# First token group of the final layer gathered during the last expert tile, with that tile's rows added from SBUF

## What was changed

For each token of the first group, the slot numbers are compared with the first row of the last block (`last_from`). GpSimd gathers the group's rows during the last tile, from all blocks but the last; a token whose row lies in the last block gets row 0 with weight 0. VectorE marks, for each token, its row in the last block (`last_hot`), TensorE turns the marks, and after the tile multiplies them with the tile's rows in `y_sb`; VectorE adds that with the gate. Groups 1 to 5 are gathered as before.

```diff
@@ gpsimd
+            def gather_results(g, source, index, column):
+                for t in range(2):
+                    for n, y in ((0, y1), (1, y2)):
+                        at = column(t, n)
+                        pool.indirect_dma_start(
+                            out=y[:, t, :], out_offset=None, in_=source,
+                            in_offset=bass.IndirectOffsetOnAxis(ap=index[:, at:at + 1], axis=0)
+                            ).then_inc(s_gat[t], 16)
...
                     pool.wait_ge(s_yst, 16 * k)
                     pool.sem_inc(s_yfree, 1)
+                if k == TILES - 1:
+
+                    pool.wait_ge(s_safe, 1)
+                    gather_results(0, moe_dram[0:ROWS - P, :], safe_at, lambda t, n: 2 * n + t)
...
             pool.wait_ge(s_yst, 16 * TILES)
-            for g in range(GROUPS):
-                if g >= 1:
-                    pool.wait_ge(s_comb, 2 * g)
-                    pool.wait_ge(s_fxp, 2 * g)
-                for t in range(2):
-                    for n, y in ((0, y1), (TT, y2)):
-                        pool.indirect_dma_start(
-                            out=y[:, t, :], out_offset=None, in_=moe_dram,
-                            in_offset=bass.IndirectOffsetOnAxis(ap=slots[:, n + 2 * g + t:n + 2 * g + t + 1], axis=0)
-                            ).then_inc(s_gat[t], 16)
+            for g in range(1, GROUPS):
+                pool.wait_ge(s_comb, 2 * g)
+                pool.wait_ge(s_fxp, 2 * g)
+                gather_results(g, moe_dram, slots, lambda t, n: TT * n + 2 * g + t)
@@ tensor, in small(), ahead of the second layer
+                if not after:
+                    pe.wait_ge(s_lhot, 2)
+                    for t in range(2):
+                        mm = pe.transpose(xp_bank(0)[:, t * P:(t + 1) * P], last_hot[:, t, :], ident)
+                    mm.then_inc(s_lsp, 1)
                 second_layer(k, 1, lambda c: h + c // 2 + 1 + 2)
@@ tensor, after the last tile
+            pe.wait_ge(s_lsel, 1)
+            pe.wait_ge(s_ya, TILES + 1)
+            for t in range(2):
+                pe.matmul(rows_bank(t), last_sel[:, t, :], y_sb[:, 0, :], start=True, stop=True).then_inc(s_lyp, 1)
@@ scalar, in small()
                 if last:
+                    act.wait_ge(s_lsp, 1)
+                    act.copy(last_sel[:], xp_bank(0)[:, 0:RT].rearrange("p (t r) -> p t r", t=2)).then_inc(s_lsel, 1)
 
                     for i in (1, 2):
                         ffn_high(i, 0)
@@ vector
             unit(UNITS - 1, 1)
+            own = slots[:].rearrange("p (n t) -> p n t", n=2)[:, :, 0:2]
+            last_from = float((RUNS - 1) * P)
+            step(dve.tensor_copy(first_slot[:], own))
+            step(dve.tensor_scalar(in_last[:], first_slot[:], last_from, None, ALU.is_ge))
+            step(dve.tensor_scalar(not_last[:], first_slot[:], last_from, None, ALU.is_lt))
+            step(dve.tensor_tensor(safe_slot[:], first_slot[:], not_last[:], ALU.mult))
+            dve.tensor_copy(safe_at[:].rearrange("p (n t) -> p n t", n=2), safe_slot[:]).then_inc(s_safe, 1)
+            step(dve.tensor_tensor(last_row[:], first_slot[:, 0], first_slot[:, 1], ALU.max))
+            step(dve.tensor_scalar(last_row[:], last_row[:], -last_from, None, ALU.add))
+            for t in range(2):
+                dve.tensor_scalar(last_hot[:, t, :], row_no, last_row[:, t:t + 1], None,
+                                  ALU.is_equal).then_inc(s_lhot, 1)
+            for n, gate in enumerate((gate1, gate2)):
+                step(dve.tensor_tensor(first_gate[:, n], gate[:, 0:2], not_last[:, n], ALU.mult))
+                step(dve.tensor_tensor(last_gates[:, n], gate[:, 0:2], in_last[:, n], ALU.mult))
+            step(dve.tensor_tensor(last_gate[:], last_gates[:, 0], last_gates[:, 1], ALU.add))
             small(3 * UNITS, 10 * UNITS, 0)
+            def combine_first():
+                for t in range(2):
+                    dve.wait_ge(s_gat[t], 32)
+                    dve.tensor_scalar(y1[:, t, :], y1[:, t, :], first_gate[:, 0, t:t + 1], None,
+                                      ALU.mult).then_inc(s_comb1, 1)
+                    dve.wait_ge(s_comb1, t + 1)
+                    step(dve.scalar_tensor_tensor(y1[:, t, :], y2[:, t, :], first_gate[:, 1, t:t + 1],
+                                                  y1[:, t, :], ALU.mult, ALU.add))
+                for t in range(2):
+                    dve.wait_ge(s_lyp, t + 1)
+                    dve.scalar_tensor_tensor(y1[:, t, :], rows_bank(t), last_gate[:, t:t + 1], y1[:, t, :],
+                                             ALU.mult, ALU.add).then_inc(s_comb, 1)
...
-            combine(0)
+            combine_first()
             combined_low(0)
```

More of the change, by code:

```diff
@@ L117, in cluster_attention_moe_ffn @@
         slots = sb("slots", [P, 2 * TT], U32)
+        first_slot = sb("first_slot", [P, 2, 2])
+        in_last = sb("in_last", [P, 2, 2])
+        not_last = sb("not_last", [P, 2, 2])
+        safe_slot = sb("safe_slot", [P, 2, 2])
+        safe_at = sb("safe_at", [P, 4], U32)
+        first_gate = sb("first_gate", [P, 2, 2])
+        last_gates = sb("last_gates", [P, 2, 2])
+        last_gate = sb("last_gate", [P, 2])
+        last_row = sb("last_row", [P, 2])
+        last_hot = sb("last_hot", [P, 2, P])
+        last_sel = sb("last_sel", [P, 2, P])
         row_token = sb("row_token", [P, RUNS], U32)
@@ L300, in cluster_attention_moe_ffn @@
         s_fl = sem("ffn_low_parts_ready")
+        s_safe = sem("indices_outside_last_slot_ready")
+        s_lhot = sem("last_slot_rows_marked")
+        s_lsp = sem("last_slot_marks_in_psum")
+        s_lsel = sem("last_slot_marks_turned")
+        s_lyp = sem("last_slot_rows_in_psum")
         s_gat = [sem(f"rows_gathered{t}") for t in range(2)]
```

## The program it belongs to

```python
x = attention(q, k, v, centroids)            # 1536 x 512
for e in range(8):                           # mixture of experts
    for k in range(2):
        mask = top2[:, k] == e
        h = np.maximum(x[mask] @ w1[e], 0.0)                 # 512 -> 1024
        out[mask] += top2_w[mask, k, None] * (h @ w2[e])     # 1024 -> 512
h = np.maximum(np.maximum(out @ f1, out @ f2), out @ f3)     # 512 -> 768
return h @ f_out                                             # 768 -> 512
```

## Baseline

| | before |
|---|---|
| median of 3 runs | 988.84 us (987.85 to 989.02) |
| profiled execution | 988.54 us, span 986.2 us |
| TensorE matmul busy | 885.7 us (90%) |
| VectorE / ScalarE / GpSimd busy | 621.5 / 494.4 / 162.4 us |
| mean granted TensorE clock | 0.971 |

### One profiled run, no edit

One profiled execution on the slowest core, in us unless ns is written; L12 is line 12 of the kernel. 1 busy time (PEld: TensorE's weight loads), 2 busy tenths in 40 slices (PEclk: granted clock), 3 DMA queues, 4 the chain that ended last, 5 costly groups with the idle time before them and its releaser, 6 DMA issues.

```text
span 986.2 us, 17893 instructions
## 1 busy us (share of the span) xinstructions
PE 885.7 (90%) x5873; PEld 805.5 (82%) x5873; DVE 621.5 (63%) x1041; ACT 494.4 (50%) x905; POOL 162.4 (16%) x176
## 2 busy tenths in 40 slices
PE   4888998999989817999999999999993899999998
PEld 3777887888878707898898989999882899999997
DVE  3788888888888784866767667576765424223322
ACT  2767676767667523755646565575654112011111
POOL 2223322232223111101111020111101211011000
PEclk9999999999999957999999999999997899999999
DMA  6112122132110046986878778697765120121000
GB/s 133 35 33 61 45 56 48 32 72 56 32 48 1 31 137 220 341 281 228 296 229 272 246 246 280 222 302 225 244 248 181 44 65 24 40 64 43 21 22 22
DMA packets 132206, 128.78 MB, mean 131 GB/s; under 512 B 58064, under 2 KB 103248, under 8 KB 132176
## 3 DMA queue, kind: packets, MB, share of 16 engines
q1 hardware_dynamic: 125488, 105.84, 34.8%
q0 software_dynamic: 6688, 22.55, 6.9%
HBM read 113.95 MB, written 14.42 MB: 130 GB/s over the span
## 4 chain that ended last, share of the span: by engine, by line
PE 74%; DVE 13%; issue 6%; ACT 3%; DMA 2%; POOL 1%; DVEq 0%; SPq 0%; ACTq 0%; POOLq 0%
PE ps L794 17%; PE ps L796 17%; PE ps L795 17%; PE ps L737 5%; PE ps L711 5%; PE ps L694 2%; PE ps L674 2%; DVE probsT_lo L1268 2%; PE ps L685 2%; PE ps L701 1%; PE ps L703 1%; PE ps L671 1%; DVE w_lo L1393 1%; PE ps L787 1%; DVE q_hl L1192 1%
## 5 line engine op out<-in xcount | busy, mean ns | idle before, releaser
L1393 DVE TENSOR_TENSOR w_lo<-raw,w_hi 128x1024 fp32r<-128x1024 f32 x152 | 182.2, 1223 | 73.1 <-ACT w_hi L1024 72.8
L1024 ACT CAST w_hi<-raw 128x1024 fp32r<-128x1024 f32 x152 | 155.5, 1051 | 49.8 <-PE ps L796 49.8
L794 PE MATMUL ps<-xT_hi,ffn_w_hi 128*128 128x256 f32 x432 | 123.3, 285 | 3.5 <-DVE xT_lo L1493 1.8
L795 PE MATMUL ps<-xT_lo,ffn_w_hi 128*128 128x256 f32 x432 | 122.8, 284 | 0.0
L796 PE MATMUL ps<-xT_hi,ffn_w_lo 128*128 128x256 f32 x432 | 122.7, 284 | 0.0
L794 PE MATMUL ps<-xT_hi,w_hi 128*128 128x256 f32 x384 | 109.9, 286 | 1.9 <-DVE xT_lo L1401 1.9
L796 PE MATMUL ps<-xT_hi,w_lo 128*128 128x256 f32 x384 | 109.7, 286 | 0.0
L795 PE MATMUL ps<-xT_lo,w_hi 128*128 128x256 f32 x384 | 109.7, 286 | 0.0
L1246 DVE TENSOR_REDUCE negmax<-ps 128x1 f32<-128x768 f32 x96 | 91.5, 954 | 25.7 <-PE ps L703 18.5
L1268 DVE TENSOR_TENSOR probsT_lo<-ps,probsT_hi 128x384 fp32r<-128x384 f32 x192 | 97.5, 549 | 10.1 <-ACT probsT_hi L991 9.3
L794 PE MATMUL ps<-w_hi,hT_hi 128*128 128x512 f32 x248 | 98.9, 399 | 2.8 <-DVE hT_lo L1451 2.8
(11 more groups left out here) (176 smaller groups left out, 1813.5 us busy)
## 6 DMA issues: line engine op xcount, KB each, us to landing
raw<-in_moe_w SPq DMA_DIRECT2D x152, 512.0 KB, 4.6
qk<-in_q SPq DMA_DIRECT2D x32, 192.0 KB, 2.9
expert_out<-y_sb POOLq DMA_DIRECT2D x12, 512.0 KB, 3.6
f_raw<-in_ffn_w SPq DMA_DIRECT2D x3, 1536.0 KB, 11.5
qk<-in_k SPq DMA_DIRECT2D x16, 192.0 KB, 3.3
vals<-in_v SPq DMA_DIRECT2D x16, 192.0 KB, 3.2
x<-x_pair SPq DMA_DIRECT2D x8, 384.0 KB, 3.1
out<-y_sb SPq DMA_DIRECT2D x6, 512.0 KB, 2.8
```

Of the source, the lines that this page charges most:

```text
L794: pe.matmul(dst, a_hi, b_hi, start=first, stop=False)
L795: pe.matmul(dst, a_hi, b_lo, start=False, stop=False)
L1024: act.copy(w_part(0, c), raw[:, c, :]).then_inc(s_split_a, 1)
L1393: dve.tensor_tensor(w_part(1, c), raw[:, c, :], w_part(0, c).bitcast(F32), ALU.subtract).then_inc(s_split_d, 1)
```

## A guess before measuring

The prediction took a copy, store, gather and combine chain that idles TensorE as the bound. 6 us saved, less 2.5 us lateness and TensorE's matmuls about level, put the combine at 761.0, 3.7 us earlier: 985.2 us, range 983.0 to 988.0.

## On the chip

The kernel needs nearly the same time, 0.3% less.

| | before | after |
|---|---|---|
| median, 17 runs each | 988.01 us (986.15 to 990.45) | 985.40 us (982.53 to 987.59) |
| profiled execution's span | 986.2 us | 981.4 us |
| VectorE busy | 621.5 us | 624.8 us |
| mean granted TensorE clock | 0.971 | 0.970 |

The ratio is 0.997, 95% interval 0.9959 to 0.998: 3.0 us faster, between 2.0 and 4.1. The forecast was 3.7 us less than the 988.8 us known then.

A forecast was written before the change was run, and what follows sets the result against it.

The forecast's parts named there:

- the chain copy, store, gathers, combine: Before the final layer: ScalarE's copy ends at 752.78, last gather lands at 763.37, combine ends at 764.67, TensorE idle.
- The new limit: Behind the copy: VectorE's split, four operations (2.5 us) and two additions of 0.75 end the combine near 758.5 without side effects.
- the late third weight: Final layer's third weight: its split and ScalarE's copy of the tile's rows, behind its cast, come 2.5 us late.
- the small VectorE steps: Before VectorE's split of the first final-layer weight: twelve steps, two markings; 1.2 of 2.7 us show, delaying the third weight's load.
- the gathers beside it: Gathers, each landing 3.7 us after issue, overlap the start of the third weight's 6.44 us load and cost it 1.3 us.
- the first term: Small VectorE steps before the first final-layer weight's split delay the third weight's load by some 1.2 us.
- the second 0.6 too low: The term for gathers overlapping the start of the third weight's load, estimated at 1.3 us.
- The plain matmuls: TensorE behind the copy: two matmuls of 512 columns, 2 us each, from 755.7 to near 759.7, about level with VectorE.
- The rest shifts as a whole: Final layer after the combine: all of it moves by the 3.7 us gained, so 988.8 becomes 985.2.
- The way to the other side: Gathers hold up the third weight's load 4 us more than taken; combine ends at 765.0, kernel 989.2; chance of slower 0.07.

## Review

### Why the prediction was right, with one term of it mis-sized

The kernel became 3.0 us faster (2.0 to 4.1), and the main cause is that the first group's four gathers no longer stand between the last expert tile and the final layer. With the gathers alone put back behind the last store, and all the rest of the change kept, the kernel took 990.55 us against 985.40, and the combine of the first group ended 6.2 us later. In that form the change is a loss of 1.8 us in the medians (990.55 against 988.76 for the kernel before, measured beside it).

**What bounds the kernel there.** The forecast read the chain copy, store, gathers, combine, with TensorE idle. That holds: the wait of TensorE's transposes for the combine was 13.8 us before; it is 4.1 us for the copy and 1.8 us for the combine after. From the start of ScalarE's copy of the last rows to the end of the combine it took 12.5 us before and 6.2 after.

**The new limit.** The forecast named VectorE: the split of the third final-layer weight, four operations on the gathered rows, two additions, with TensorE's two plain matmuls about level. The trace shows it. VectorE works from 752.57 to 759.93 with gaps of hundredths, and the second matmul ends at 758.22, just before the additions begin at 758.52. Copying the last rows ahead of the weight's casts ended the matmuls 5.1 us earlier and gained nothing (985.72 us, the combine 0.2 us later). Moving the four operations ahead of the split brought 0.7 us at the combine (983.86 us in all) before the matmuls limited. Both together brought 2.1 us there (981.44 us). The steps are sized by the combine in the traces; the totals of the last two kernels are medians of four executions and too coarse for it.

**What is given back.** The forecast put 2.5 us on the late third weight: 1.2 for the small VectorE steps that delay the issue of its load, and 1.3 for the gathers beside it. The sum measured is 2.7 us, made up otherwise: the first term was put 0.3 us too high and the second 0.6 too low. That these two errors partly cancel, and the total came out so close, is luck. This is the step that was mis-sized:

- the gathers' traffic costs more, about 1.9 us. The load took 8.29 us instead of 6.44; with no gather during the tile it took 6.32. The estimate took each gather to land 3.7 us after its issue and so to overlap only the load's start. But the landings also stretched, from 3.6 us (median) before to 5.3 after, and to 6.9 for the last two, so that they stayed beside the load nearly to its end. With VectorE's operations on the gathered rows moved ahead, VectorE had to wait for the last rows until 750.5 us, 0.6 us before the load landed. The Trainium skill, page "DMA: Bandwidth & Descriptors", section "Issuing engines are not separate DMA queues", says that transfers started by SyncE and by GpSimd run on the same 16 DMA engines and interleave. The trace agrees: with both under way (745.5 to 750 us) the 16 engines are busy throughout and move 390 GB/s together, little more than the 374 of the load alone before the change (745.5 to 749 us).
- the small steps cost less, 0.9 us. They take 2.6 us (736.50 to 739.14), of which 1.55 fell into VectorE's idle time. With these steps moved into the routing stage the load was issued and landed 0.9 to 1.0 us earlier, and the kernel took 983.04 us.

**The plain matmuls.** They were put at 2 us each, with only a matmul of 96 columns to go by, which took 0.64 us; by columns alone that would be 3.4 us for 512. Both together took 3.75 us, so the size was a good guess and not worked out, and it was good only at the clock which they met: where they followed the tile's last matmul at once they took 1.95 us.

**The rest shifts as a whole.** It does: VectorE's first maximum of the final layer starts 3.6 us earlier (36.3 us instead of 39.9 behind VectorE's copy of the tile before the last, from which all is counted here), and so does the end of the span. The forecast of 3.7 us is thus within 0.1 us of the 3.6 us that the traces show, with the luck just named. The medians give 3.0 with an interval that holds both.

**The way to the other side** was that the gathers hold up the third weight by 4 us more than assumed. They held it up by some 0.6 us more than assumed.

### What to carry to other kernels

A gather moved off the critical path still runs on the DMA engines, and what it runs beside may be the next critical load: look up which transfer is in flight in the window it moves to, and what in-order work stands behind that transfer (here a cast, a copy and a split on two engines). When two chains of about equal length meet, moving either alone gains almost nothing (-0.2 and 0.7 us here) and both together gain 2.1; so a move that "does nothing" isn't yet refuted. Small preparation steps belong where their engine waits anyway: 2.6 us of them cost nearly 1 us at the start of the tile and none that the trace shows in the routing stage.

### What the runs showed of the hardware

Once TensorE waits for VectorE, its clock can shift this stretch by as much as a move does. After the change the eight transposes of the combined rows took 1.98 us, with a mean granted clock of 0.57 between 758 and 768 us, so mostly at the lower level, 1.2 GHz. With the four VectorE operations moved ahead TensorE was idle for only 0.84 us between the plain matmuls and the transposes, instead of 1.77, and the transposes took 1.09 us at the higher level; the granted clock in the same window was 0.79:

```profile
754.62 3.75 PE L914 MATMUL ps<-y_sb,last_sel 128*128 128x512 f32 x4 [5.58 <-ACT y_sb L1084]
759.22 1.09 PE L920 MATMUL ps<-cst,y 128*128 128x128 f32 x8 [0.84 <-DVE y L1543]
```

In the kernel with the copy ahead of the casts, where TensorE had been idle for 7.10 us before the transposes, the clock between 758 and 768 us was 0.50, and the stretch from the final layer's first matmul to VectorE's first maximum took 7.7 us instead of 6.3. The wait alone does not tell it. With the small steps moved early TensorE had been idle for 2.02 us, longer than the 1.77 after the change, and yet the transposes took 1.09 us at the higher level; the stretch behind them then took 7.1 us. The Trainium skill, page "TensorE: Matmul & The Clock Gate", section "What's actually happening", says that the default state of this clock is throttled and activity releases it; the rows with the longest and the shortest idle time fit that, and those of 1.77 and 2.02 us are not told apart by it. Differences of 1 us between variants of this stretch are therefore not to be read from the total time alone.
